# An FFN of three split passes written as plain fp32 on two column halves, with four expert slots loaded when attention ends

### What is the reference?

```python
def _attn_ref(q, k, v):                       # q, k, v: (4, 8, 1152, 64)
    q_pool = q.reshape(B, H, S // 2, 2, D).mean(axis=3)
    scores = scale * np.matmul(q_pool, k.transpose(0, 1, 3, 2))
    attn = np.exp(scores - scores.max(-1)); attn /= attn.sum(-1) + 1e-09
    return np.matmul(attn, v)

def _moe_ref(x, w_in, w_out):                 # x: (2304, 512), w_in: (512, 2048), w_out: (2048, 512)
    h = x @ w_in
    g = np.where(h > 0.0, h, 1.0 * (np.exp(np.minimum(h, 0.0)) - 1.0))
    return (g @ w_out).astype(np.float32)

def _moe2_ref(x, phi, w1, w2):                # phi: (512, 32), w1: (8, 512, 1024), w2: (8, 1024, 512)
    logits = x @ phi
    d = softmax(logits, axis=0)
    slot_input = (d.T @ x).reshape(8, 4, 512)
    for e in range(8):
        slot_out[e] = np.maximum(slot_input[e] @ w1[e], 0.0) @ w2[e]
    return softmax(logits, axis=1) @ slot_out.reshape(32, 512)
```

### What does the change do?

The FFN's matmuls take the unsplit fp32 operands. Each 128-column weight tile is used as two matmuls of 64 weight columns, which write the lower and the upper 64 rows of the output. The split tiles, and the ScalarE and VectorE instructions that made them, are gone. The weights go from DRAM straight to their place, five blocks during attention (from step 20 on), the others when attention ends. The unnormalised hidden values have six buffers instead of three, and the inverse softmax sums have tiles of their own. The ring of expert slots lies over other tiles: slots 7 to 10 wait only for the end of attention, slot 0 for the third chunk's first stage, the others for the last chunk.

```diff
-    xh = sb("xh", [P, PB, CH], F32R)
     acc2_early, = overlay(("acc2_early", [P, 2, HALF], F32))
-    xl = sb("xl", [P, PB, CH], F32R)
+    inv_late = sb("inv_late", [P, 2, PB, CH])
...
-    NG, NST = 3, 3
-    WLEAD = W_EARLY
-    W = sb("W", [P, 2, NF, 2, 512], F32R)
+    NG = 6
+    W = sb("W", [P, 2, NF, 512])
+    sb("early_slots", [P, 4, 4 * EF])
     spare_half, = overlay(("spare_half", [P, 4 * EF // 2], F32))
-    gf, = overlay(("gf", [P, NG, CH], F32))
-    gl = sb("gl", [P, NG, CH], F32R)
-    gh = sb("gh", [P, NG, CH], F32R)
+    gf = sb("gf", [P, NG, CH])
...
-    def split(k):
-
-        return s_xl, (SLOT * (k + 1) - 1) // (PB * CH) + 1
-
-    slots = [(0, [split(0)] * 4), (1, [split(1)] * 4), (3, [used_in(t) for t in range(4)])]
-    for i in range(3):
-        slots.append((7 + i, [used_out(4 * i + t) for t in range(4)]))
-        slots.append((4 + i, [used_in(4 * i + 4 + t) for t in range(4)]))
-    slots += [(2, [used_in(NF - 1)] * 4), (10, [used_out(12 + t) for t in range(4)])]
+    def used_x(k):
+
+        c = (min(SLOT * (k + 1), NCH * PB * CH) - 1) // (PB * CH)
+        return s_H, h_at[("H", c, NF - 1)] + 1
+
+    behind_attention = (s_H, h_at[("SUM", NH - 1)] + 1)
+    slots = [(0, [used_x(0)] * 4)] + [(k, [behind_attention] * 4) for k in range(7, NRING)]
+    for i in range(2):
+        slots.append((3 + i, [used_in(8 * i + 2 * t + 1) for t in range(4)]))
+        slots.append((5 + i, [used_out(8 * i + 2 * t + 1) for t in range(4)]))
+    slots += [(1, [used_x(1)] * 4), (2, [used_x(2)] * 4)]
...
+    EARLY_AT = 20
+    W_GROUPS = (range(0, W_EARLY), range(W_EARLY, 8), range(8, 12), range(12, NF))
+
+    def w_group(f):
+        return sum(f >= group[0] for group in W_GROUPS) - 1
+
+    def weights_landed(side, f):
+        return d_w[side][w_group(f)], 16 * len(W_GROUPS[w_group(f)])
...
+        def load_in(f):
+            sp.dma_start(W[:, 0, f, :].rearrange("p (t n) -> p t n", t=PB),
+                         w_in.rearrange("(t p) f -> p t f", p=P)[:, :, f * P:(f + 1) * P]).then_inc(d_w[0][w_group(f)], 16)
+
+        def load_out(f):
+            sp.dma_start(W[:, 1, f, :], w_out[f * P:(f + 1) * P, :]).then_inc(d_w[1][w_group(f)], 16)
...
-            if h == NH - 2:
-                sp.wait_ge(s_qs, NP)
-                sp.wait_ge(s_xn, 3)
-                load_weights(0)
-                sp.wait_ge(s_xn, 4)
-                for f in range(1, NST):
-                    load_weights(f)
-            if h == NH - 1:
-                for f in range(NST, W_EARLY):
-                    sp.wait_ge(s_wl, f - NST + 1)
-                    load_weights(f)
+            if h >= EARLY_AT and h % 2 == 0 and (h - EARLY_AT) // 2 < W_EARLY:
+                load_in((h - EARLY_AT) // 2)
+                load_out((h - EARLY_AT) // 2)
...
-        for f in range(W_EARLY, NF):
-            sp.wait_ge(s_wl, f - NST + 1)
-            load_weights(f)
-            if f == 8:
+        sp.wait_ge(s_T, KT * NH)
+        for f in range(W_EARLY, 8):
+            load_in(f)
+        sp.wait_ge(s_pv, KT * NH)
+        for f in range(W_EARLY, 8):
+            load_out(f)
+        for f in range(8, NF):
+            load_in(f)
+            load_out(f)
+            if f == 9:
                 store_sums(NH - 1)
-            if f == 9:
+            if f == 13:
...
-        for n in range(3):
+        for n in (1, 2, 3, 4, 0):
             for t in range(4):
                 load_expert_weights(n, t)
-        for n in range(3, 9, 2):
+        for t in range(4):
+            load_expert_weights(5, t)
+            load_expert_weights(6, t)
+        for t in range(3):
+            load_expert_weights(7, t)
+            load_expert_weights(8, t)
+        load_expert_weights(7, 3)
+        for n in (9, 10):
             for t in range(4):
                 load_expert_weights(n, t)
-                load_expert_weights(n + 1, t)
-        for n in range(9, NPIECE):
+        load_expert_weights(8, 3)
+        for n in range(NRING, NPIECE):
...
             if c == 0:
-                pe.wait_ge(s_wl, f + 1)
+                pe.wait_ge(*weights_landed(0, f))
             if f == 0:
-                pe.wait_ge(s_xl, c + 1)
-            o = h_bank(item)[:, 0:CH]
+                pe.wait_ge(s_xn, c + 1)
+            o = h_bank(item)
             for t in range(PB):
-                hi, lo = W[:, 0, f, 0, t * P:(t + 1) * P], W[:, 0, f, 1, t * P:(t + 1) * P]
-                mm(o, hi, xh[:, t, :], start=(t == 0), stop=False)
-                mm(o, hi, xl[:, t, :], start=False, stop=False)
-                ins = mm(o, lo, xh[:, t, :], start=False, stop=(t == PB - 1))
+                for m in range(2):
+                    at = t * P + 64 * m
+                    ins = mm(o[64 * m:64 * m + 64, 0:CH], W[:, 0, f, at:at + 64], x[:, c, t, :], start=(t == 0),
+                             stop=(t == PB - 1))
             ins.then_inc(s_H, 1)
 
         def stage2(c, f):
             n = NF * c + f
-            pe.wait_ge(s_gl, n + 1)
+            pe.wait_ge(s_g, n + 1)
+            if c == 0:
+                pe.wait_ge(*weights_landed(1, f))
             if f == 0 and c:
                 pe.wait_ge(s_ya, c)
                 pe.wait_ge(s_yd, c)
...
                 pe.wait_ge(s_sum, NH - 1)
                 pe.wait_ge(s_red, len(in_order))
             for t in range(PB):
-                o = psum[:, Y_BANKS[t], 0:CH]
-                hi, lo = W[:, 1, f, 0, t * P:(t + 1) * P], W[:, 1, f, 1, t * P:(t + 1) * P]
-                mm(o, hi, gh[:, n % NG, :], start=(f == 0), stop=False)
-                mm(o, hi, gl[:, n % NG, :], start=False, stop=False)
-                ins = mm(o, lo, gh[:, n % NG, :], start=False, stop=(f == NF - 1))
+                o = psum[:, Y_BANKS[t], :]
+                for m in range(2):
+                    at = t * P + 64 * m
+                    ins = mm(o[64 * m:64 * m + 64, 0:CH], W[:, 1, f, at:at + 64], g(n), start=(f == 0), stop=(f == NF - 1))
...
-        def weights_hi(f):
-            act.wait_ge(d_w[f % NST], 32 * (f // NST + 1))
-            if f >= 8:
-                act.wait_ge(s_pv, KT * NH)
-                act.wait_ge(s_H, h_at[("SUM", NH - 1)] + 1)
-            elif f >= W_EARLY:
-                act.wait_ge(s_T, KT * NH)
-            act.copy(W[:, :, f, 0, :], wst[:, f % NST, :, :]).then_inc(s_wh, 1)
-
-        def split_x(c):
-            act.wait_ge(s_xn, c + 1)
-            if c:
-                act.wait_ge(s_H, h_at[("H", c - 1, NF - 1)] + 1)
-            act.copy(xh[:, :, :], x[:, c, :, :]).then_inc(s_xh, 1)
...
-        def hidden_hi(n):
-            act.wait_ge(s_g, n + 1)
-            if n >= NG:
-                act.wait_ge(s_y, n - NG + 1)
-            act.copy(gh[:, n % NG, :], g(n)).then_inc(s_gh, 1)
...
-        def weights_lo(f):
-            dve.wait_ge(s_wh, f + 1)
-            dve.tensor_tensor(W[:, :, f, 1, :], wst[:, f % NST, :, :], W[:, :, f, 0, :].bitcast(F32),
-                              ALU.subtract).then_inc(s_wl, 1)
-
-        def x_lo(c):
-            dve.wait_ge(s_xh, c + 1)
-            if c == 0:
-                dve.wait_ge(s_acc, added_before(NH - 2))
-            dve.tensor_tensor(xl[:, :, :], x[:, c, :, :], xh[:, :, :].bitcast(F32), ALU.subtract).then_inc(s_xl, 1)
...
-        def hidden_lo(n):
-            dve.wait_ge(s_gh, n + 1)
-            dve.tensor_tensor(gl[:, n % NG, :], g(n), gh[:, n % NG, :].bitcast(F32), ALU.subtract).then_inc(s_gl, 1)
```

More of the change, by code:

```diff
@@ L89, in soft_moe_kernel @@
     x = sb("x", [P, NCH, PB, CH])
-    xh = sb("xh", [P, PB, CH], F32R)
     acc2_early, = overlay(("acc2_early", [P, 2, HALF], F32))
-    xl = sb("xl", [P, PB, CH], F32R)
+    inv_late = sb("inv_late", [P, 2, PB, CH])
     W_EARLY = 5
     NBATCH = NP // PB
-    _, klr, qlr = overlay(("early_in_of_lo", [P, W_EARLY * 2 * 512], F32), ("klr", [P, NB, SK], F32R),
+    _, klr, qlr = overlay(("early_in_of_lo", [P, W_EARLY * 512], F32), ("klr", [P, NB, SK], F32R),
                           ("qlr", [P, NB, SQ], F32R))
-    (_, kraw, qs, nmT, vs, acc, onesel, mx, _, _, khr, pt, qhr, bdq, nmb, rows, sums_st, qraw) = overlay(
-        ("early_in", [P, W_EARLY * 2 * 512], F32),
+    (_, kraw, qs, _, _, nmT, vs, khr, pt, acc, onesel, mx, qhr, bdq, nmb, rows, sums_st, qraw) = overlay(
+        ("early_in", [P, W_EARLY * 512], F32),
         ("kraw", [P, NB, SK], F32),
         ("qs", [P, NB, SQ], F32),
+        ("unused", [P, (NF - W_EARLY) * 512 - NB * (SK + SQ)], F32),
+        ("early_out", [P, W_EARLY * 512], F32),
         ("nmT", [P, 2, SQ + 64], F32R),
         ("vs", [P, NB, 2, KT * D], F32),
+        ("khr", [P, NB, SK], F32R),
+        ("pt", [P, NPT, 2, HALF], F32),
         ("acc", [P, 2, 2, HALF], F32),
@@ L106, in soft_moe_kernel @@
         ("mx", [P, 2, 5, 2, 3], F32),
[L107 to L110, removed]
         ("qhr", [P, NB, SQ], F32R),
@@ L146, in soft_moe_kernel @@
     yT, y = overlay(("yT", [P, PB, CH], F32), ("y", [TT, 3, DM], F32))
-    wst = sb("wst", [P, NST, 2, 512])
```

(30 more changed lines are left out.)

### What does the profiler show before the change?

How to read it: one execution, slowest core, us unless ns; L and a number is a source line. 1 busy time by engine, 2 the same in 40 slices (tenths; PEclk the granted TensorE clock), 3 DMA queues, 4 the chain that set the end, 5 groups by cost and what they waited for, 6 DMA issues and landing times.

```text
span 869.7 us, 17986 instructions
## 1 busy us (share of the span) xinstructions
PE 852.4 (98%) x7348; PEld 717.0 (82%) x7348; DVE 502.6 (58%) x730; ACT 416.5 (48%) x872; POOL 376.0 (43%) x255
## 2 busy tenths in 40 slices
PE   5999999999999999999999999999999999999997
PEld 3677777777777777779999999999999999999733
DVE  6777777787777777757634444434333433443423
ACT  3677777777776677685422323223223322232303
POOL 4989999999999999992000000000000000000000
PEclk9999999999999999999999999999999999999999
DMA  6312222422243221036202002000000000676998
GB/s 194 119 61 79 83 84 84 120 83 83 85 145 95 67 64 49 2 123 195 73 2 73 1 1 97 1 1 2 1 1 1 1 1 1 221 244 225 315 362 305
DMA packets 55762, 81.35 MB, mean 94 GB/s; under 512 B 7296, under 2 KB 41344, under 8 KB 55680
## 3 DMA queue, kind: packets, MB, share of 16 engines
q1 hardware_dynamic: 55680, 80.20, 28.0%
HBM read 75.33 MB, written 4.87 MB: 92 GB/s over the span
## 4 chain that ended last, share of the span: by engine, by line
PE 96%; DVE 2%; ACT 1%; issue 1%; DMA 0%; ACTq 0%
PE psum L740 17%; PE psum L809 8%; PE psum L791 8%; PE psum L811 8%; PE psum L793 8%; PE psum L810 8%; PE psum L792 8%; PE psum L679 4%; PE psum L719 4%; PE psum L724 3%; PE psum L722 3%; PE psum L726 3%; PE psum L962 2%; PE psum L939 2%; PE psum L633 1%; DVE mx L1293 1%
## 5 line engine op out<-in xcount | busy, mean ns | idle before, releaser
L1077 ACT ACTIVATE pt<-psum 128x576 f32<-128x576 f32 x288 | 166.5, 654 | 36.5 <-PE psum L727 31.0
L1293 DVE TENSOR_REDUCE mx<-psum 128x2 f32<-128x1024 f32 x128 | 153.4, 1218 | 47.7 <-PE psum L680 47.4
L740 PE MATMUL psum<-pt,vs 128*64 128x288 f32 x1152 | 147.6, 409 | 0.8 <-ACT pt L1077 0.5
L1211 ACT ACTIVATE gf<-psum 128x384 f32<-128x384 f32 x96 | 47.2, 492 | 193.1 <-PE psum L793 192.5
L1492 DVE TENSOR_SCALAR gf<-gf 128x384 f32<-128x384 f32 x96 | 35.4, 368 | 178.5 <-ACT gf L1211 178.5
L809 PE MATMUL psum<-gh,W 128*128 128x384 f32 x384 | 131.5, 343 | 0.0
L740 PEld LDWEIGHTS psum<-pt,vs 128*64 128x64 f32 x1152 | 80.0, 137 | 62.0 <-issue 6.9
L810 PE MATMUL psum<-gl,W 128*128 128x384 f32 x384 | 128.4, 334 | 0.0
L811 PE MATMUL psum<-gh,W 128*128 128x384 f32 x384 | 128.4, 334 | 0.0
L791 PE MATMUL psum<-xh,W 128*128 128x384 f32 x384 | 128.4, 334 | 0.0
L793 PE MATMUL psum<-xh,W 128*128 128x384 f32 x384 | 128.3, 334 | 0.0
(11 more groups left out here) (171 smaller groups left out, 1954.3 us busy)
## 6 DMA issues: line engine op xcount, KB each, us to landing
ring<-in_w SPq DMA_DIRECT2D x62, 512.0 KB, 5.6
vs<-in_v SPq DMA_DIRECT2D x16, 576.0 KB, 5.0
qraw<-in_qT SPq DMA_DIRECT2D x15, 576.0 KB, 3.8
kraw<-in_kT SPq DMA_DIRECT2D x15, 576.0 KB, 3.8
out<-ob SPq DMA_DIRECT2D x18, 256.0 KB, 2.8
wst<-in_w_in SPq DMA_DIRECT2D x16, 256.0 KB, 2.9
wst<-in_w_out SPq DMA_DIRECT2D x16, 256.0 KB, 3.3
wst<-inverse_out SPq DMA_DIRECT2D x6, 288.0 KB, 4.4
```

Of the source, the lines that this page charges most:

```text
L740: ins = mm(psum[64 * s:64 * s + 64, o_bank(h), 0:HALF], vs[:, p % NB, s, kt * D:(kt + 1) * D], pt[:, slot_in_pt(i), s, :], start=(kt == 0) ...
L1077: act.activation(pt[:, slot_in_pt(i), :, :], t_pair(h, kt)[:, :, 0:HALF], ACT.Exp, scale=SCALE).then_inc(s_exp, 1)
L1293: dve.tensor_reduce(mx[:, b, u // 2, :, u % 2], unit_pair(unit), AX.X, ALU.max).then_inc(s_red, 1)
```

### How long did it take before?

| | |
|---|---|
| median of 3 runs | 872.96 us |
| profiled execution, its own time | 871.55 us |
| its span | 869.7 us |
| TensorE matmul busy | 852.4 us (98%) |
| VectorE busy | 502.6 us (58%) |
| ScalarE busy | 416.5 us (48%) |
| GpSimd busy | 376.0 us (43%) |
| granted TensorE clock, mean | 0.999 |

### What was predicted before the run?

The prediction took TensorE to bound the kernel from the end of attention to the tail. It summed 873 + 118 (four-pass FFN blocks) - 2 (removed splits and early slots, 1 us each) = 989 us, range 968 to 1004.

### Did it help?

The edit cost 11.2% of the run time.

The kernel after the change takes 969.59 us (median of 3 runs, 969.3 to 970.6) against 872.96 us. The ratio is 1.1116, with a 95% interval of 1.109 to 1.1141: slower by 96.6 us, inside the predicted range and near its low end.

What follows compares the result with a forecast made beforehand.

Steps and rivals of the forecast that it cites:

- TensorE bounds the FFN: From the end of attention to the tail the chain of waits is matmul after matmul; 768 blocks at 0.52 us, 399 us.
- Four passes instead of three, for two halves side by side too: FFN weight blocks: two 64-column halves side by side cost four passes, 160 ns each at 384 columns, against three passes before.
- 8 ns more on each pass, 0.673 us a block, +118 us: FFN blocks: passes of 160 + 8 ns make 0.673 us, 0.153 us more than before, times 768: +118 us.
- 2 us that the forecast took off for other things: Gains subtracted in the sum: 1 us at a few waits from removed splits, 1 us for four early expert slots.
- the supposed excess: V product: a pair of halves read as 0.513 us, some 8 ns over 120 ns on each of four passes.
- The splits that went are off the path, 1 us: Removed casts and subtractions of x, weights and hidden values are ScalarE and VectorE work off the path, returning 1 us.
- The four early slots, 1 us: Four expert slots loaded after attention relieve the DMA queues late; the tail is closed TensorE work, so 1 us gained.
- The way to a faster kernel: a pair in two passes, 0.34 us a block: FFN pairs go through in two passes: block 0.34 us, FFN 258 us, kernel 732 us; chance of faster 0.04.

### Why was the prediction right?

The main cause: plain fp32 goes through TensorE in four passes where the split form has three, and TensorE bounds the kernel through the whole FFN. "Passes" are trips of all columns through the array, 160 ns each for 384 columns at 2.4 GHz. A block of 128 x 128 weights over 384 columns took 0.520 us before and takes 0.645 us after; 768 blocks make 96 us, and the kernel became 96.6 us slower (872.96 to 969.59 us). With the new matmuls alone put into the kernel before, and everything else of it kept, it took 969.45 us: they are the whole loss.

- **TensorE bounds the FFN.** Right. It is 96% of the chain that ended last in both kernels, its FFN matmuls have no idle time before them, and the granted clock is 1.00 in both. With one of three products left out the kernel took 750.2 us, 123 less.
- **Four passes instead of three, for two halves side by side too.** Right. With 128-column weights in place of the halves the plain form took 967.8 us at the same 0.645 us a block. The forecast took this from the V product, which already had the new form. The Trainium skill, page "FP8 and Floating Point Precision", section "TensorE Precision Notes", gives true FP32 as four passes through the array; the trace agrees, 0.645 us being four times 160 ns and 5 ns more.
- **8 ns more on each pass, 0.673 us a block, +118 us.** This is the term that was mis-sized: a pair of halves has some 5 ns over four passes in all, not 33, and the term is 96 us. The forecast divided the length of a group in the timeline (3.08 us, 24 records of the V product) by its six pairs. That length runs to the modelled end of the last record, 0.41 us long, of which only 0.24 belong to the pace. Taken as 11 steps and one record it gives 0.486 us for 288 columns, four passes of 120 ns and some 5 more; the same for 384 columns is the 0.645 us that was measured. The term is 22 us too large for this alone; 2 us that the forecast took off for other things didn't come either, so its 989 us were 19 us above the measured time. The range of 968 to 1004 us held by 1.6 us, and with some luck: its low end was to stand for blocks at a bare 0.64 us, but that is 92 us more, or 963 us with the 2 us off. The right block of 0.645 us put into the same sum gives 967 us, just outside. Two runs that looked for the supposed excess found none: with the same data in both halves of the V product 872.6 us, and with one wait for all nine exponentials of a head, in place of a wait before each pair, 884.8 us, the pairs at the old pace in both. The Trainium skill, page "Perfetto Trace Analysis", section "Tensor Engine Instruction (MATMUL, LD_WEIGHTS)", warns that the end of a TensorE record is a model and not a measurement; the 2.75 us groups that start 2.58 us apart agree.
- **The splits that went are off the path, 1 us.** Right, and even less. With the new matmuls put into the old staging, with all casts, subtractions and weight loads kept, the kernel took 969.45 us against 969.59.
- **The four early slots, 1 us.** Right in kind, nothing to measure in size. With their loads put off until the last chunk the kernel took 970.1 us. From the last FFN matmul to the end there are 54.8 us before the change, after it and in that run.
- **The way to a faster kernel: a pair in two passes, 0.34 us a block.** It wasn't so. A block took 0.645 us, and with its columns cut from 384 to 192 a group of four took 1.30 us, 0.325 each: again four passes (of 80 ns) and some 5 ns.

### What carries over to other kernels?

Where TensorE is the whole chain, count passes times columns. Three fp32r passes (0.520 us a block) beat four plain ones (0.645 us), and what the split costs on ScalarE and VectorE is free for as long as a block's matmuls outlast it. With one of three products left out 123 of the 133 us that they weigh came back. With two left out, the 1.39 us of matmuls for a block of hidden values were shorter than the 1.92 us that ScalarE and VectorE need from one such block to the next, and only 193 of 266 us came back. Read a pace from start to start of records, or as (length - one record) / (steps - 1); a group's length divided by its steps is too long, here by 6% for the 12 steps of 24 records. Where fewer bits will do, three bf16 passes took 847.2 us, 25.6 less than the three fp32r passes.

### What did the runs show that was not expected?

- An fp32r pass of 128 x 128 weights carries 11 to 13 ns over its stream (173 for 160, 131 for 120) and stays at some 112 ns with 192 columns (80 of stream); weights of 64 rows, two side by side, have 110 ns or so with 128 columns (53 of stream). A pair of plain fp32 halves carries 5 ns over four passes, with 192 columns too. The Trainium skill, page "TensorE: Matmul & The Clock Gate", section "LDWEIGHTS (loading the stationary operand)", has a load's time as its columns over 1.2 in ns, an estimate of 107 for 128 columns, near this floor; the load records themselves last 188 ns. What the 11 to 13 ns are stays open: they went in the bf16 run, which changed both the load and the type.
- A bf16 pass of 384 columns took 162 ns with loads of 0.10 us.
- The kernel with one product a block had a granted clock of 0.89 in a stretch of its FFN (430 to 460 us), with TensorE busy 26.5 of 30 us; the kernels before and after, with TensorE busy throughout, stayed at 1.00. The 0.89 is a mean between the levels of 1.2 and 2.4 GHz: TensorE had been busy for 1.0 of 3.5 us, waiting for the split of x, and then stood at 0.50, the level of 1.2 GHz, from 433.5 to 437.7 us, where 12 passes took 4.18 us. That is part of why passes taken away gave back less than they weighed.
